# Expert order on VectorE, other places for casts, squares and raw reads, half waits in a fused linear attention + MoE + FFN kernel

### What is the reference?

```python
for t in range(S):                       # attention: B,H,S,D = 4,8,768,48
    state = alpha[:, :, t, :, None] * state + einsum('bhd,bhe->bhde', k[:, :, t], v[:, :, t])
    y[:, :, t] = einsum('bhd,bhde->bhe', q[:, :, t], state)
x = y.transpose(0, 2, 1, 3).reshape(3072, 384)
# experts: E, F = 8, 1024
logits = (x / (norm(x) + 1e-6)) @ (emb / (norm(emb) + 1e-6)).T / tau
expert_idx = argmax(logits, axis=1); gate_w = softmax(logits)[arange(N), expert_idx]
out[mask_e] = gate_w[mask_e, None] * (maximum(x[mask_e] @ w1[e], 0) @ w2[e])
# feed-forward: 384 -> 2048 -> 384
h = x @ w_in
y = where(h > 0, h, exp(minimum(h, 0)) - 1) @ w_out
```

### What was edited?

- The order of experts (`order`, `ord_f`) is computed on VectorE (Y4 to Y7) where GpSimd did it (X0 to X3); GpSimd keeps the steps that follow from it, and SyncE's raw reads wait for Y7 and no longer for GpSimd's last X step.
- The first expert's casts change engines: VectorE casts w1 (W2, at the end of the round before the last), ScalarE casts w2 (Wc, in its old place).
- The six partial squares (SP) and yT1 move from before the last round's first evictions to places between later steps.
- GpSimd's root of batch 2 is split around the mask step M1.
- From expert 2 on, the next raw read is issued right behind each lower part.
- On TensorE, M1 orders its products by part and waits for the lower input before the last third; M2 waits for He0 first and He1 at half; HT0 and HT1 of the first tile come before M11 of the second.

```diff
--- before.py
+++ after.py
@@ -285,7 +285,7 @@
 
         SLOW = ({"LA": ("Rl", "Rx", "Dl")}, {"R": ("Rc", "Rb", "Ro"), "F": ("Rs",), "LA": ("Rn", "Rd", "Rw")},
                 {"R": ("Rp", "Rr"), "S5": ("Ng", "Nk"), "LA": ("Ns", "Nt", "Nr")})
-        SOON = ({"LA": ("Rl", "Rx", "Dl")}, {"R": ("Rc", "Rb", "Ro"), "F": ("Rs",), "LA": ("Rn", "Rd", "Y0", "Y1", "Y2", "Y3"), "Qh1": ("Rw", "Rp", "Rr")},
+        SOON = ({"LA": ("Rl", "Rx", "Dl")}, {"R": ("Rc", "Rb", "Ro"), "F": ("Rs",), "LA": ("Rn", "Rd", "Y0", "Y1", "Y2", "Y3", "Y4", "Y5", "Y6", "Y7"), "Qh1": ("Rw", "Rp", "Rr")},
                 {"R": ("Ng", "Nk"), "S5": ("Ns", "Nt", "Nr")})
         LAST = ({"LA": ("Rl", "Rx", "Dl", "N0", "Rc", "Rb", "Ro", "Rs", "Rn", "Rd", "Rw", "Rp", "Rr", "Rz", "Ng", "Nk", "Ns", "Nt", "Nr")},)
         ROUTE_VE = [SLOW] * (BATCHES - 2) + [SOON, LAST]
@@ -293,7 +293,7 @@
         ROUTE_AC = [({}, {}, {"Ln0": ("Gq",)})] * (BATCHES - 2) + [({}, {}, {"St5": ("Gq",)}), ({"Ln1": ("SL", "Gq")},)]
         ROUTE_PO = [({"Zm": ("ID",)},)] * BATCHES
         PARTIAL = BATCHES - 1
-        X_STEPS, P_STEPS = 8, 9
+        X_STEPS, P_STEPS = 4, 9
 
         def steps_of(table, n):
             return [(name, n + lag) for name, lag in table if 0 <= n + lag < PAIRS
@@ -321,17 +321,22 @@
             if n == PAIRS - 1:
                 i = place_of(out_, "S5") + 1
                 out_[i:i] = [("M1", n)]
-                out_ += [("W2", 0), ("W3", 0), ("NM", PARTIAL)]
-                out_.insert(place_of(out_, "M0") + 1, ("W1", 0))
+                out_ += [("W1", 0), ("NM", PARTIAL), ("W3", 0)]
+                out_.insert(place_of(out_, "M0") + 1, ("W0", 0))
             if n == PAIRS - 2:
-                out_.append(("W0", 0))
+                out_.append(("W2", 0))
             return out_
 
         def steps_ac(n):
             out_ = with_route(ROUND_AC, ROUTE_AC, n)
             if n == round_of(PARTIAL, -2):
-                out_ += [("Wc", 0)] + [("SP", PARTIAL * C + j) for j in range(C)]
+                out_.append(("Wc", 0))
             if n == round_of(PARTIAL, -1):
+                out_.remove(("yT1", n - 1))
+                i = place_of(out_, "Kt1") + 1
+                out_[i:i] = [("yT1", n - 1)] + [("SP", PARTIAL * C + j) for j in range(2)]
+                i = place_of(out_, "St5") + 1
+                out_[i:i] = [("SP", PARTIAL * C + j) for j in range(2, C)]
                 out_ += [("SM", PARTIAL)]
             for b, r in batches_of(n):
                 if r == 0 and b < PARTIAL:
@@ -349,7 +354,8 @@
                     out_ += [("PM", b)] + roots + [("SC", b * C + j) for j in range(C)]
                 elif b == PARTIAL - 1 and r == 1:
                     i = place_of(out_, "M1")
-                    out_[i:i] = roots
+                    out_[i + 1:i + 1] = roots[2:]
+                    out_[i:i] = roots[:2]
                     out_ += [(f"X{i}", b) for i in range(X_STEPS)]
                 elif b == PARTIAL - 1 and r == 2:
                     out_ += [("SC", b * C + j) for j in range(C)]
@@ -667,12 +673,12 @@
                     x, part = divmod(i, 2)
                     upper_, lower_ = (t[:, W12[x]] for t in parts_of(0))
                     if name == "W2":
-                        ve.wait_ge(s_raw0[1], 16)
-                        return ve.tensor_copy(upper_, raw[1][:, :])
+                        ve.wait_ge(s_raw0[0], 16)
+                        return ve.tensor_copy(parts_of(0)[0][:, W12[0]], raw[0][:, :])
                     if x:
-                        veA.wait(ve, "W2", 0)
+                        acA.wait(ve, "Wc", 0)
                         return ve.tensor_tensor(lower_, raw[1][:, :], upper_.bitcast(F32), ALU.subtract)
-                    acA.wait(ve, "Wc", 0)
+                    veA.wait(ve, "W2", 0)
                     cols = slice(part * KD * F // 2, (part + 1) * KD * F // 2)
                     return ve.tensor_tensor(lower_[:, cols], raw[0][:, cols], upper_[:, cols].bitcast(F32), ALU.subtract)
                 if name == "Y0":
@@ -688,6 +694,18 @@
                 if name == "Y3":
                     veA.wait(ve, "Y2", n)
                     return ve.tensor_reduce(chosen[:, :], fold[:, :], AX, ALU.min)
+                if name == "Y4":
+                    veA.wait(ve, "Y3", n)
+                    return ve.tensor_scalar(spread[0][:, :], iota_2[:, :], chosen[:, :], None, ALU.add)
+                if name == "Y5":
+                    veA.wait(ve, "Y4", n)
+                    return ve.tensor_scalar(spread[1][:, :], spread[0][:, :], 0.0, float(E), ALU.is_lt, ALU.mult)
+                if name == "Y6":
+                    veA.wait(ve, "Y5", n)
+                    return ve.tensor_tensor(ord_f[:, :], spread[0][:, :], spread[1][:, :], ALU.add)
+                if name == "Y7":
+                    veA.wait(ve, "Y6", n)
+                    return ve.tensor_copy(order[:, :], ord_f[:, 0:E])
                 if name == "Rl":
                     veA.wait(ve, "LA", n * PPB + PPB - 1)
                     return ve.tensor_scalar(flat(lt), LR[:, tiles, :].rearrange("p j e -> p (j e)"), rtau[:, :], None, ALU.mult)
@@ -810,8 +828,8 @@
                     acA.wait(ac, "SS", n - 1)
                     return ac.activation(sq[:, 0:DM], xb[n // C % 2][:, n % C, 0:DM], ACT.Square, accum_out=ss[:, n:n + 1])
                 if kind == "Wc":
-                    ac.wait_ge(s_raw0[0], 16)
-                    return ac.activation(parts_of(0)[0][:, W12[0]], raw[0][:, :], ACT.Copy)
+                    ac.wait_ge(s_raw0[1], 16)
+                    return ac.activation(parts_of(0)[0][:, W12[1]], raw[1][:, :], ACT.Copy)
                 if kind == "SP":
                     acA.wait(ac, "Yn1", PAIRS - 3)
                     acA.wait(ac, "SP", n - 1)
@@ -867,21 +885,13 @@
 
         def turn(po, i):
 
-            veA.wait(po, "Y3", PARTIAL - 1)
+            veA.wait(po, "Y6", PARTIAL - 1)
             poA.wait(po, f"X{i - 1}", PARTIAL - 1)
             if i == 0:
-                return po.tensor_scalar(spread[0][:, :], iota_2[:, :], chosen[:, :], None, ALU.add)
+                return po.tensor_scalar(spread[0][:, :], ord_f[:, :], float(REGION), None, ALU.mult)
             if i == 1:
-                return po.tensor_scalar(spread[1][:, :], spread[0][:, :], 0.0, float(E), ALU.is_lt, ALU.mult)
+                return po.tensor_scalar(rows0[:, :], rows_i[:, :], spread[0][:, 0:1], None, ALU.add)
             if i == 2:
-                return po.tensor_tensor(ord_f[:, :], spread[0][:, :], spread[1][:, :], ALU.add)
-            if i == 3:
-                return po.tensor_copy(order[:, :], ord_f[:, 0:E])
-            if i == 4:
-                return po.tensor_scalar(spread[0][:, :], ord_f[:, :], float(REGION), None, ALU.mult)
-            if i == 5:
-                return po.tensor_scalar(rows0[:, :], rows_i[:, :], spread[0][:, 0:1], None, ALU.add)
-            if i == 6:
                 return po.tensor_copy(first[:, :], rows0[:, 0:2])
             assert i == X_STEPS - 1
             return po.tensor_tensor(row_step[:, :], spread[0][:, 1:E + 1], spread[0][:, 0:E], ALU.subtract)
@@ -1085,24 +1095,23 @@
             for x in range(2):
                 po.wait_ge(s_w, 1 + x)
             po.wait_ge(s_xd[EARLY], 16)
-            po.wait_ge(s_xd[EARLY + 1], 16)
             for x in range(2):
                 upper_load(po, 1, e, x)
                 raw_load(po, e, x, s_raw)
-            for x in range(2):
-                lower_part(po, 1, x)
-            po.wait_ge(s_c, len(ladder))
-            for k in range(2, E):
-                e = expert_at(po, k)
-                for x in range(2):
-                    po.wait_ge(s_w, 2 * k - 1 + x)
-                    raw_load(po, e, x, s_raw)
-                end = po.value_load(end_i[0:1, k - 2:k - 1], min_val=1, max_val=TILES)
-                for x in range(2):
-                    hold(po, peD.sems["M2" if x else "M11"], end, pool_waits)
-                    upper_load(po, k, e, x)
+            for k in range(1, E):
                 for x in range(2):
                     lower_part(po, k, x)
+                    if k + 1 < E:
+                        e = expert_at(po, k + 1)
+                        po.wait_ge(s_w, 2 * k + 1 + x)
+                        raw_load(po, e, x, s_raw)
+                if k == 1:
+                    po.wait_ge(s_c, len(ladder))
+                if k + 1 < E:
+                    end = po.value_load(end_i[0:1, k - 1:k], min_val=1, max_val=TILES)
+                    for x in range(2):
+                        hold(po, peD.sems["M2" if x else "M11"], end, pool_waits)
+                        upper_load(po, k + 1, e, x)
 
         def xt_bank(t):
             return bank[7 if t == 1 else 0]
@@ -1129,10 +1138,12 @@
                     k_ = position(t)
                     pe.wait_ge(s_w, k_ * 2 + 1)
                     off = half_of(k_)
-                    veD.wait(pe, "Xe", t)
+                    acD.wait(pe, "Xe", t)
```

(17 more changed lines are left out.)

### What does the profiler show before the change?

One profiled execution on the slowest core, in us unless ns is written; L12 is line 12 of the kernel. 1 busy time (PEld: TensorE's weight loads), 2 busy tenths in 40 slices (PEclk: granted clock), 3 DMA queues, 4 the chain that ended last, 5 costly groups with the idle time before them and its releaser, 6 DMA issues. The chain is left out here.

```text
span 937.6 us, 16275 instructions
## 1 busy us (share of the span) xinstructions
PE 888.5 (95%) x5729; PEld 782.8 (83%) x5729; DVE 441.7 (47%) x830; ACT 321.8 (34%) x708; POOL 272.9 (29%) x281
## 2 busy tenths in 40 slices
PE   7999999777999999999998899999999999999994
PEld 4777877567999988999997789899999899999993
DVE  6788788663222222222223845445445445445442
ACT  2555656532222222222222223333323323323221
POOL 2213344631663476448721800100101001001001
PEclk8999999889999999999999999999999999999998
DMA  9787875538669677976822601001001001000000
GB/s 151 116 134 118 166 128 103 198 108 275 214 212 313 246 227 218 310 253 192 231 61 89 190 1 33 36 1 35 35 1 49 19 1 62 7 1 34 1 1 34
DMA packets 140975, 107.92 MB, mean 115 GB/s; under 512 B 103354, under 2 KB 129074, under 8 KB 140898
## 3 DMA queue, kind: packets, MB, share of 16 engines
q0 software_dynamic: 25696, 66.09, 21.8%
q1 hardware_dynamic: 115202, 40.79, 21.0%
HBM read 89.51 MB, written 17.35 MB: 114 GB/s over the span
## 5 line engine op out<-in xcount | busy, mean ns | idle before, releaser
L1148 PE MATMUL bank<-WX,hdTh 128*128 (+1 forms) x496 | 129.1, 342 | 4.5 <-DVE hdTl L1199 3.3
L1322 POOL DMA_INDIRECT out<-of,idi x24 | 23.6, 984 | 368.8 <-DVE of L1393 301.8
L1136 PE MATMUL bank<-WX,xdTh 128*128 (+1 forms) x372 | 118.9, 401 | 4.4 <-POOL WX L1080 2.5
L1080 POOL TENSOR_TENSOR WX<-raw_w,WX 128x3072 fp32r<-128x3072 f32 x14 | 95.3, 6825 | 79.5 <-DMA WX<-moe_w 67.4
L1366 PE MATMUL bank<-xT_h,wi_h 128*128 128x512 f32 x288 | 114.2, 396 | 0.1
L1366 PE MATMUL bank<-xT_l,wi_h 128*128 128x512 f32 x288 | 113.8, 395 | 0.0
L1366 PE MATMUL bank<-xT_h,wi_l 128*128 128x512 f32 x288 | 113.7, 395 | 0.0
L1433 DVE TENSOR_SCALAR em<-ee 128x512 f32<-128x512 f32 x96 | 50.6, 527 | 132.9 <-ACT ee L1411 130.6
L1411 ACT ACTIVATE ee<-bank 128x512 f32<-128x512 f32 x96 | 57.3, 596 | 146.3 <-PE bank L1366 146.3
L1414 ACT ACTIVATE g_h<-gg 128x512 fp32r<-128x512 f32 x96 | 60.7, 632 | 125.5 <-DVE gg L1438 120.5
L1442 DVE TENSOR_TENSOR g_l<-gg,g_h 128x512 fp32r<-128x512 f32 x96 | 70.5, 735 | 60.6 <-ACT g_h L1414 59.3
(11 more groups left out here) (205 smaller groups left out, 1412.0 us busy)
## 6 DMA issues: line engine op xcount, KB each, us to landing
WX<-moe_w POOLq DMA_DIRECT2D x14, 1536.0 KB, 15.9
raw_w<-moe_w POOLq DMA_DIRECT2D x14, 1536.0 KB, 11.1
xd<-sorted_x SPq DMA_DIRECT2D x31, 193.0 KB, 5.2
sorted_y<-yd SPq DMA_DIRECT2D x31, 192.5 KB, 4.1
xg<-sorted_y SPq DMA_DIRECT2D x6, 770.0 KB, 4.4
nat_a<-alpha SPq DMA_DIRECT2D x32, 144.0 KB, 3.2
nat_k<-k SPq DMA_DIRECT2D x32, 144.0 KB, 3.4
nat_q<-q SPq DMA_DIRECT2D x32, 144.0 KB, 3.6
```

What stands on the lines that cost most here:

```text
L1080: po.tensor_tensor(lower[:, cols], raw[x][:, :], upper[:, cols].bitcast(F32), ALU.subtract).then_inc(s_w, 1)
L1136: last = pe.matmul(bank[3 + i][:, :], xdT[t % 2][a][:, k * P:(k + 1) * P], WX[:, bass.ds(off + (b * WE + k * F + i * COLS), COLS)], start= ...
L1148: last = pe.matmul(bank[5][:, 0:DM], hdT[a][:, k * P:(k + 1) * P], WX[:, bass.ds(off + (b * WE + KD * F + k * DM), DM)], start=(k == 0 and ...
L1322: po.indirect_dma_start(out=out, out_offset=bass.IndirectOffsetOnAxis(ap=idi[:, GT * g + t:GT * g + t + 1], axis=0), in_=of[t][:, :], in_o ...
```

### How fast was the old version?

| | |
|---|---|
| median of 3 runs | 936.2 us (935.18 to 936.99) |
| profiled execution, its own time | 939.15 us |
| its span | 937.6 us |
| TensorE matmul busy | 888.5 us (95%) |
| VectorE, ScalarE, GpSimd busy | 441.7, 321.8, 272.9 us |
| granted TensorE clock, mean | 0.983 |
| TensorE waiting for ScalarE's ktsb | 5.7 us, once |

### What was expected?

The prediction took TensorE to be the limit nearly everywhere. Its terms, 2 + 0.4 + 3.2 + 2.0 = 7.6 us, were cut to 7 us off 936.2, giving 929.2 us, 8 in 10 between 926.0 and 933.2.

### Did it help?

New time over old: 0.9924, so faster.

| | before | changed |
|---|---|---|
| median | 937.13 us (935.18 to 939.19, 7 runs) | 930.5 us (928.23 to 933.35, 7 runs) |
| ratio, 95% interval | | 0.9924 [0.9902, 0.9946] |
| span of the profiled execution | 937.6 us | 926.6 us |

The profiled execution of after is the fastest of its seven and that of before one of the slowest (939.15 us by its own time), so the 11 us between the two spans overstate the change.

What follows compares the result with a forecast made beforehand.

Steps and rivals of the forecast that it cites:

- the last pair: End of attention: squares moved and raw read issued about 4.4 us earlier bring ScalarE's eviction near 180.0, winning TensorE 2 us.
- the split root: GpSimd's root in attention: mask goes first, removing TensorE's 1.7 us wait; four extra VectorE operations leave 0.4 us.
- TensorE's order: First two expert tiles: earlier transposes, half the input sufficing and first-layer products not waiting for lower input save 3.2 us.
- the early raw reads: Expert tiles: raw reads issued early leave the upper read alone on the queues; of 2.5 us waited for WX, 2.0 go.
- the two attention terms: End of attention: 2 us from the earlier last eviction plus 0.4 us from letting the mask go first.
- this queue among its risks: SyncE: loads of v ahead keep the raw read from going earlier; cast stalls 3.9 us longer, ending at 938.5 us.
- a small allowance for this on the sorted tiles: Start of experts: some of the 7.6 us may become waits for sorted tiles of xd, so 7 us is taken.
- the danger: ScalarE's cast before the last eviction takes the later-landing second tile; at today's issue the eviction comes 3.9 us later.

### Why was the prediction right, and which of its terms were not?

The changed kernel took 930.5 us, ratio 0.9924 [0.9902, 0.9946] to the kernel before; the prediction had said 929.2 us. Below, microseconds between two kernels are differences of their ratios to the kernel before, which ran beside each, and most are known to about 2.5 us only. **The main cause is the end of the attention**: with that part of the change undone and the rest kept, the kernel took 5.2 us more than the changed one (0.9979 for 0.9924). With GpSimd's old loop over the experts' weights put back it took 3.9 us more, so that is the second cause, and the intervals do not part the two sizes. In the old order TensorE stood 5.7 us in front of the last pair of heads because ScalarE waited for a raw weight tile, cast it and squared six tiles first. Two things shortened that: the raw read is issued 4.2 us earlier, and the six squares (2.9 us) are behind the eviction. With the read late again the kernel took 7.3 us more, with the squares in their old place 4.4 us more, both with the swapped casts.

The prediction's mechanism for this main cause held. Its sum (2 us for the last pair, 0.4 for the split root, 3.2 for TensorE's order, 2.0 for the early raw reads) did not hold term by term: one term was far too large and the others were too small, and that they cancelled to 7.1 us measured for 7 forecast is luck.

1. *The last pair, 2 us.* The steps were: the raw read goes at 165.3 us, the second tile is usable near 177.2, the eviction comes near 180.0. Measured in two profiles of the changed kernel: read at 165.5 and 165.4, ScalarE's cast started at 176.5 and 176.2, eviction at 179.2 and 178.8. The stretch up to the last routing product shrank by 4.4 us in the one and by 2.2 in the other, and undoing the whole attention part cost 5.2, for 2.4 us in the two attention terms together. The sum had no term for the clock. The same twelve products take 1.65 us at the low clock and 0.94 at the full one, and from 160 to 190 us the granted clock had a mean of 0.83 before, and of 0.89 and 0.83 in the two profiles. Where it was low for as long as before, the stretch shrank by 2.2 us, about what the two terms said; the further 2.2 us of the other profile go with the higher clock. The one was the slowest execution of six and the other the fastest of seven, so how much of the 5.2 us is the clock is not shown.
2. *The split root, 0.4 us.* This is the step that failed most. The prediction followed the wait for the mask on TensorE and saw it return as a wait for VectorE. It did, 1.7 us for 1.7 us. But with the root whole the kernel took 4.0 us more. The mask step holds the product that frees the buffer of v, the loads of v stand in SyncE's queue ahead of the raw read, and with the root whole the read left 1.8 us later and so did the eviction. The prediction had this queue among its risks and not in its sum. The other 2 us are not assigned. With the casts on their old engines, where only the first tile is wanted early, a whole root cost 1.9 us, which its interval does not part from nothing.
3. *TensorE's order, 3.2 us.* Right in what it removes, wrong in what it brings. The waits at the first four tiles fell from 5.2 to about 2.2 us in every profile that has the new order. Undone, the kernel took 0.8 us more; put alone into the kernel before, it gave 0.9997 [0.9982, 1.0013], which excludes 3.2 us (0.9966). The second expert's weights are read only once the third sorted tile is there (the fourth, in the loop before), and TensorE got them 20 to 22 us behind the issue of that read in all profiles that wait for them (issue at 214.3 us and first product at 235.5 in one of the changed kernel). So it waits there for a good part of what it saved: 0.9 and 1.9 us in the two profiles of the changed kernel, none with TensorE's old order, 2.2 us with the new order alone. The prediction had put a small allowance for this on the sorted tiles; it is the weights, and larger.
4. *Raw reads early, 2.0 us.* The mechanism was that the upper read finds the queues free. It held in the main: with the old loop the two upper reads of one expert took 17.2 us from issue to landing, in the changed kernel 10.9 and 8.9, though the second raw read still overlapped the first of them. The size was 3.9 us with the old loop put back. The profile of that kernel shows 2.8 us of it as waits for weights at two later changes of expert (0.65 and 2.15 us); the rest is not assigned.

The terms may not add: the attention part is worth 5.2 us and GpSimd's loop 3.9 when each is taken out alone, and all parts together give 7.1. With some 2.5 us of doubt on each of the two, this can be noise as well.

The casts were named in the prediction as the danger, "the cast that stays there now takes the second raw tile". They are a loss: with the casts on their old engines and the rest of the change kept the kernel took 927.8 us, 0.9881 [0.9851, 0.9912], by the ratios 4.0 us less than the changed one. The second tile comes 10 to 12 us behind its issue, the first 6.4, and ScalarE could use the first at 173.6 us. With VectorE's splits also spread into its gaps it was 925.7 us, and with the last mask but one ahead of VectorE's scan 925.5 us, 0.9870 [0.9844, 0.9897], clear of the changed kernel. In these two TensorE waited 2.7 and 2.5 us for the first sorted tile, a wait that no other profile has, so there the tokens come last and no longer ScalarE. With the old casts the early read may be worth little: the first tile had landed 2.9 us before ScalarE took it. That was not tried by itself.

### What carries over to other kernels?

When two big reads are issued one behind the other, give the tile that lands first to the engine that others wait for; here, putting the swapped casts back gave 4.0 us, by intervals that just touch. Before counting a wait that goes, look for what the engine does next and whether that has a time of its own: of TensorE's 3 us at the first tiles 0.9 to 2.2 went into a wait for weights that no step of TensorE could hasten. And follow a queue through what stands ahead in it, since a mask on one engine held a weight read through the loads of v.

### What did the runs show of the hardware?

**The granted clock fell behind waits of 1.7 us in some executions and not in others.** In one profile of the changed kernel it was at 0.50 from 170 to 175 us, behind a wait of 1.68 us; in another the same wait left it at 1.00 and it fell behind the next, 2.50 us. Over all profiles that have this wait of about 1.7 us for VectorE's asb, the clock fell within some 2.5 us behind it in three and stayed at 1.00 up to 175 us in four. The executions of one kernel spread over 5 us (928.2 to 933.4), and one profile is no measure of a change of this size.

**VectorE's em is held by GpSimd's subtraction.** At the start of the feed-forward layer in the changed kernel (VectorE, then GpSimd):

```profile
506.68 2.81 DVE L1447 TENSOR_SCALAR em<-ee 128x512 f32<-128x512 f32 x1 [0.22 <-DVEq L408]
```

```profile
507.36 1.84 POOL L1299 TENSOR_TENSOR wo_l<-raw_o,wo_h 128x768 fp32r<-128x768 f32 x1
```

The same em takes 0.43 us where GpSimd is idle. It ends 0.3 us behind GpSimd's instruction, and so do the two other long ones of this profile (1.84 and 1.86 us). By the Trainium skill, *SBUF — State Buffer*, section "SBUF: two separate sides", VectorE and GpSimd share a pair of ports that is an exclusive lock, held for a whole instruction. The trace agrees in the end of the wait: 2.81 us is no mere slowing of 0.43 us, it ends with GpSimd's instruction. It does not show who held the ports first: em began 0.68 us before that instruction and would have been done 0.25 us before it, and in that time GpSimd was issuing a DMA. How many em are held differs between executions, and the part from the last expert tile to the end took 430.7 to 435.1 us in the profiles, with no tie to what had been changed.

**Two raw reads fill the queues.** From 170 to 175 us, with the two reads of 1.5 MB under way, the DMA engines moved 389 GB/s at a busy share of 1.05. The Trainium skill, *SBUF — State Buffer*, gives about 436 GB/s as the DMA ports' peak in the same section. At 389 GB/s one read of 1.5 MB takes about 4 us (an estimate from that rate), and the second read landed some 4 us or more behind the first (10 to 12 us from issue for 6.4). Another queue for it was not tried.
